# The first step's x as a product of y with a matrix of ones, all first scores ahead of the first y, and the first k-v products in block 0

## The edit

Step 0 is done in another order, and x of step 0 is made in PSUM by TensorE: each unit's y (all 128 partitions, gaps zero) is the moving operand, and a window of a matrix with two identities of 48 in it (`to_x`) is the stationary one; six fp32 matmuls of 256 columns add up the three slabs. `put_y`, the first moves and the waits on them are gone, as is `keep_warm` behind the visits. The k-v products of step 0 and the copies of the four states stand in block 0. Two of the first four q_dec are made by VectorE, w1's first piece comes and is split in three parts, w1's second piece is loaded earlier and by another queue, begin_decay(4) stands ahead of block 0, and at the end of a group its last move is issued ahead of loads.

```diff
-    VISITS = [(0, 0, None, None), (1, 1, None, None), (None, None, None, 0), (None, 2, None, None), (None, None, None, 1),
-              (None, 3, None, None), (None, None, None, 2), (None, None, None, 3),
-              (None, None, 0, None), (2, None, 1, None), (3, None, 2, None), (None, None, 3, None)]
+    VISITS = [(None, n, (), None) for n in range(UG)] + [(None, None, (), n) for n in range(UG)]
     BEFORE_MLP = len(VISITS)
+    VISITS += [(None, None, tuple(range(UG)), None), (UG, UG, (), None)]
...
-        for j in (1, 3, 4, 6, 8) if g == 0 else (0, 1, 3, 4, 5, 7, 8, 9):
+        for j in (0, 1, 3, 4, 6, 8) if g == 0 else (0, 1, 3, 4, 5, 7, 8, 9):
...
-            PREPARE_AT.update({(g, j): n + 4 for n, j in enumerate((0, 1, 2, 4, 6, 8, 10))})
+            PREPARE_AT.update({(g, j): n + 5 for n, j in enumerate((1, 2, 4, 6, 8, 10))})
...
+        def x_of(group, k):
+            return x_raw[:, k, 0:GROUPS1[group][1] if group < NG1 else N] if group else x_bank(k)
+        def x_bank(k):
+            return (turn_ps, out_ps[:, 2, :], out_ps[:, 0, :])[k][:, 0:W]
+        Z_ZERO = PAIR * D
+        to_x = act_flat[:, N:N + Z_ZERO + 192]
...
SyncE:
-                sp.dma_start(w1_staged(0), w1[:, 0:PIECE1]).then_inc(w1_loaded[0], 16)
+                for m in range(PARTS):
+                    at = slice(m * PART, (m + 1) * PART)
+                    sp.dma_start(w1_staged(0)[:, at], w1[:, at]).then_inc(first_w1_loaded[m], 16)
                 load_f(4)
+                sp.dma_start(w1_staged(1), w1[:, PIECE1:2 * PIECE1]).then_inc(w1_loaded[1], 16)
                 load_kq(4)
-                move_y(0)
-                move_y(1)
-                move_y(2)
...
+                        soon = made is not None and Unit(made).group != Unit(made + 1 if made + 1 < UNITS else 0).group
+                        if soon:
+                            move_y(made)
                         if early:
                             load_kq(turned + 3)
-                        if made is not None:
-                            if b.g == 0:
-                                load_v(made + 4)
+                        if made is not None and b.g == 0:
+                            load_v(made + 4)
+                        if made is not None and not soon:
                             move_y(made)
...
GpSimd:
-                pool.memset(y_t[:, :, :], 0.0).then_inc(slot_gaps_set, 1)
+                pool.wait_ge(gate_done, UG)
+                pool.memset(to_x, 0.0).then_inc(rows_set, 1)
...
ScalarE:
-                    if n < UG:
-                        act.copy(y[rows[1], :, :, :], banks(v)[rows[1], :, Y_COL:STATE_COL].rearrange("p r (c t) -> p c r t", c=BLOCKS)).then_inc(y_copied, 1)
+                    if n < UG:
+                        act.copy(y, banks(v)[:, :, Y_COL:STATE_COL].rearrange("p r (c t) -> p c r t", c=BLOCKS)).then_inc(y_copied, 1)
...
+                for n in range(UG):
+                    take_k(n)
+                for n in range(UG):
+                    take_y(n)
                 x_first_part(0)
-                take_state(1)
-                take_state(2)
-                take_state(3)
...
+                    if q == 0:
+                        for n in range(UG):
+                            take_state(n)
...
VectorE:
+                decay_q(0)
+                decay_q(2)
+                for n in range(UG):
+                    after_visit(score_visit[n])
+                first_w1_second_part(0)
+                first_w1_second_part(1)
+                x_second_part(0, [0])
+                first_w1_second_part(2)
+                x_second_part(0, [1, 2])
+                begin_decay(4)
                 w1_second_part(1)
...
TensorE:
+                for n in range(UG):
+                    turn(n)
                 for v in range(BEFORE_MLP):
-                    if v == 3:
-                        pe.wait_ge(scan_done, UG)
                     visit(v)
-                    keep_warm({0: 0, 1: 0, 3: 1, 5: 1, 7: 2}.get(v, 0))
-                for slot in (0, 1, 2):
-                    pe.wait_ge(y_moved[slot], 16 * moves(slot, UG))
-                    keep_warm(3)
-                pe.wait_ge(first_state_done, 2)
+                pe.wait_ge(rows_set, 1 + PAIR)
+                pe.wait_ge(scores_masked, UG)
+                for n in range(UG):
+                    wait_y(pe, n)
+                    for k in range(KC):
+                        at = Z_ZERO + k * P - n * PAIR * D
+                        if 0 <= at <= Z_ZERO + 64:
+                            first = n == 0 or at > Z_ZERO
+                            end = pe.matmul(x_bank(k), to_x[:, at:at + P], y_t[:, n, :], start=first, stop=not first)
+                            if not first:
+                                end.then_inc(x_made, 1)
```

More of the change, by code:

```diff
@@ L245, in pieces_of_pair @@
             return pieces
[L247 to L255, removed]
-        def moves(s, n):
[L259 to L266, removed]
+        MOVES = [len(pieces_of_pair(p)) for p in range(UG)]
+        def moves(s, n):
+            return sum(MOVES[m % UG] for m in range(s, n, YS) if m >= UG)
         class Unit:
@@ L288, in wait_w1, with wait_q_dec @@
         def wait_w1(eng, t):
-            eng.wait_ge(w1_split, t + 1)
+            if t:
+                eng.wait_ge(w1_split, t)
+            else:
+                eng.wait_ge(first_w1_split, PARTS)
+        def wait_q_dec(eng, n):
+            if n in (0, 2):
+                eng.wait_ge(q_dec_by_dve, n // 2 + 1)
+            else:
+                eng.wait_ge(q_dec_done, n // 2 + 1 if n < UG else n - 1)
         def wait_state(eng, n):
@@ L303, in wait_products_read @@
                 eng.wait_ge(scores_masked, scored + 1)
-            if kept is not None:
-                wait_state(eng, kept)
+            for n in kept:
+                wait_state(eng, n)
         def wait_y(eng, n):
@@ L472, in load_v, with move_y @@
                         u = Unit(n)
-                        sp.wait_ge(visit_done, max(keep_visit[n - 4], out_visit[n - 4]) + 1)
+                        sp.wait_ge(visit_done, keep_visit[n - 4] + 1)
                         for r in range(SIDES):
                             sp.dma_start(v_raw[halves[r], n % 4, :, :], v_chunks(u, r)).then_inc(v_loaded[n % 4], 16)
-                def move_y(n, pieces=slice(None)):
+                def move_y(n):
                     u = Unit(n)
                     wait_y(sp, n)
-                    wait(sp, x_split, u.group * KC)
-                    for src, slab, dst in moves_of(n)[pieces]:
+                    sp.wait_ge(x_split, u.group * KC)
+                    for src, slab, dst in pieces_of_pair(u.p):
                         sp.dma_start(x_raw[dst, slab, u.in_group], y_t[src, n % YS, :]).then_inc(y_moved[n % YS], 16)
@@ L659, in w1_first_part @@
                     pool.tensor_copy(w_hi[:, t * PIECE1:(t + 1) * PIECE1], w1_staged(t)).then_inc(first_w1_hi_done, 1)
-                for n in range(3):
+                for n in range(UG):
                     decay_k(n)
-                decay_q(0)
                 decay_q(1)
-                decay_k(3)
-                decay_q(2)
                 decay_q(3)
+                for m in range(PARTS):
+                    at = slice(m * PART, (m + 1) * PART)
+                    pool.wait_ge(first_w1_loaded[m], 16)
+                    pool.tensor_copy(w_hi[:, at], w1_staged(0)[:, at]).then_inc(first_w1_hi_done, 1)
                 for n in range(UG):
@@ L672, in _ @@
                 pool.memset(gate[:, :, :], 0.0).then_inc(gate_gaps_set, 1)
-                for t in range(AHEAD):
-                    w1_first_part(t)
+                w1_first_part(1)
+                decay_k(UG)
+                take_end(UG)
+                w1_first_part(2)
+                decay_q(UG)
                 for g in range(NG1 - 1):
@@ L741, in take_k @@
                     act.wait_ge(k_turned, n + 1)
-                    act.copy(k_rows[:, n % 2, :, :].rearrange("p c d -> p (c d)"), turn_ps[:, 0:W]).then_inc(k_rows_done, 1)
+                    act.copy(k_rows_of(n), turn_ps[:, 0:W].rearrange("p (c d) -> p c d", c=BLOCKS)).then_inc(k_rows_done, 1)
                 def take_y(n):
@@ L760, in take_y @@
                     last.then_inc(y_copied, 1)
[L762 to L768, removed]
                 def take_state(n):
@@ L774, in take_state @@
                     if n == 0:
-                        act.wait_ge(q_dec_done, UG)
-                    act.copy(by_side(state[:, n, :, :]), products_of(v)).then_inc(first_state_done, 1)
+                        for m in range(UG):
+                            wait_q_dec(act, m)
+                    act.copy(by_side(state[:, n, :, :]), products_of(v, n)).then_inc(first_state_done, 1)
                 def x_first_part(group):
@@ L785, in x_first_part @@
                         if group == 0:
-                            wait_put(act, min(k + 2, UG))
-                        if group < NG1:
```

(96 more changed lines are left out.)

106 lines of the change are left out of this document (58 added, 48 removed).

## The program it belongs to

```python
f = 1.0 / (1.0 + np.exp(-f_logit))
for t in range(S):
    state = f[:, :, t, :, None] * state + np.einsum('bhd,bhe->bhde', k[:, :, t], v[:, :, t])
    y[:, :, t] = np.einsum('bhd,bhde->bhe', q[:, :, t], state)
x = y.transpose(0, 2, 1, 3).reshape(B * S, H * D)
gate = 1.0 / (1.0 + np.exp(-(x @ w_gate)))        # 384 -> 1536
x = (gate * (x @ w_val)) @ w_out                  # 1536 -> 384
h = x @ w_in                                      # 384 -> 2048
return (h * (1.0 / (1.0 + np.exp(-1.702 * h)))) @ w_out2
```

## Where the time went without the edit

| what | before |
|---|---|
| median of 3 runs | 939.03 us (938.64 to 939.78) |
| the profiled execution | 937.35 us, its span 935.6 us |
| TensorE matmul busy | 923.4 us (99%) |
| VectorE / ScalarE / GpSimd busy | 434.8 / 328.8 / 137.1 us |
| granted TensorE clock | 1.00 in every slice |
| first matmul of block 0 | 22.28 us from the span's start |

### One profiled run, no edit

How to read it: one execution, slowest core, us unless ns; L and a number is a source line. 1 busy time by engine, 2 the same in 40 slices (tenths; PEclk the granted TensorE clock), 3 DMA queues, 4 the chain that set the end, 5 groups by cost and what they waited for, 6 DMA issues and landing times.

```text
span 935.6 us, 17906 instructions
## 1 busy us (share of the span) xinstructions
PE 923.4 (99%) x7173; PEld 773.0 (83%) x7173; DVE 434.8 (46%) x789; ACT 328.8 (35%) x709; POOL 137.1 (15%) x181
## 2 busy tenths in 40 slices
PE   8999999999999999999999999999999999999997
PEld 6899988888888888888888888888888888888886
DVE  6896565445446443553323253343443443443433
ACT  3554443333333333333234342233233332332232
POOL 6322122121112221121024410000000000000000
PEclk9999999999999999999999999999999999999999
DMA  9854332113211322320133320020200200200001
GB/s 183 219 133 90 89 77 60 44 42 79 56 46 35 90 46 46 75 47 10 60 90 97 101 68 1 4 65 1 68 1 1 68 1 0 68 1 1 34 0 37
DMA packets 108166, 52.24 MB, mean 56 GB/s; under 512 B 95472, under 2 KB 99888, under 8 KB 108080
## 3 DMA queue, kind: packets, MB, share of 16 engines
q1 hardware_dynamic: 96208, 41.56, 17.7%
q10 hardware_dynamic: 11872, 9.49, 4.0%
HBM read 37.06 MB, written 9.44 MB: 50 GB/s over the span
## 4 chain that ended last, share of the span: by engine, by line
PE 95%; DVE 2%; issue 1%; DMA 1%; SPq 0%; ACT 0%; ACTq 0%; DVEq 0%
PE up_ps L1222 17%; PE up_ps L1224 17%; PE up_ps L1223 17%; PE out_ps L1222 13%; PE out_ps L1223 12%; PE out_ps L1224 12%; PE att_ps L1182 2%; PE att_ps L1204 1%; PE turn_ps L1152 1%; PE att_ps L1193 1%; PE att_ps L1213 1%; DMA act_f<-f_t 0%; PE out_ps L1128 0%; DVE w_lo L998 0%; DVE after_prod L921 0%
## 5 line engine op out<-in xcount | busy, mean ns | idle before, releaser
L1222 PE MATMUL up_ps<-x_hi,w_hi 128*128 128x512 f32 (+1 forms) x792 | 293.3, 370 | 1.9 <-ACT act_f L829 1.0
L1224 PE MATMUL up_ps<-x_hi,w_lo 128*128 128x512 f32 (+1 forms) x792 | 292.9, 370 | 0.0
L1223 PE MATMUL up_ps<-x_lo,w_hi 128*128 128x512 f32 (+1 forms) x792 | 292.8, 370 | 0.0
L1222 PE MATMUL out_ps<-act_hi,w_hi 128*128 128x512 f32 (+1 forms) x540 | 207.6, 385 | 0.8 <-DVE act_lo L1059 0.8
L1223 PE MATMUL out_ps<-act_lo,w_hi 128*128 128x512 f32 (+1 forms) x540 | 202.7, 375 | 0.0
L1224 PE MATMUL out_ps<-act_hi,w_lo 128*128 128x512 f32 (+1 forms) x540 | 202.4, 375 | 0.0
L835 ACT CAST act_hi<-act_f 128x512 fp32r<-128x512 f32 (+1 forms) x180 | 106.5, 592 | 237.1 <-DVE act_f L1045 164.6
L1222 PEld LDWEIGHTS up_ps<-x_hi,w_hi 128*128 128x128 f32 x792 | 149.2, 188 | 28.0 <-ACT act_f L829 1.2
L1223 PEld LDWEIGHTS up_ps<-x_lo,w_hi 128*128 128x128 f32 x792 | 149.3, 188 | 25.2
L1224 PEld LDWEIGHTS up_ps<-x_hi,w_lo 128*128 128x128 f32 x792 | 149.3, 188 | 25.1
L1059 DVE TENSOR_TENSOR act_lo<-act_f,act_hi 128x512 fp32r<-128x512 f32 (+1 forms) x180 | 117.6, 653 | 77.7 <-ACT act_hi L835 77.7
(11 more groups left out here) (108 smaller groups left out, 536.7 us busy)
## 6 DMA issues: line engine op xcount, KB each, us to landing
stage<-w SPq DMA_DIRECT2D x16, 384.0 KB, 3.3
x_dram<-final SPq DMA_DIRECT2D x36, 128.0 KB, 2.7
x_raw<-x_dram SPq DMA_DIRECT2D x6, 768.0 KB, 4.7
out_t<-final SPq DMA_DIRECT2D x18, 256.0 KB, 2.1
f_raw<-f_t SPq DMA_DIRECT2D x90, 48.0 KB, 2.2
k_raw<-k_t SPq DMA_DIRECT2D x88, 48.0 KB, 2.1
q_raw<-q_t SPq DMA_DIRECT2D x88, 48.0 KB, 2.1
stage<-w ACTq DMA_DIRECT2D x7, 576.0 KB, 4.4
```

What stands on the lines that cost most here:

```text
L1222: pe.matmul(dst, w_hi[:, at:at + P], m_hi, start=first, stop=False)
L1223: pe.matmul(dst, w_hi[:, at:at + P], m_lo, start=False, stop=False)
L1224: return pe.matmul(dst, w_lo[:, at:at + P], m_hi, start=False, stop=last)
```

## A guess before measuring

TensorE, busy for 99% of the span at a granted clock of 1.00, was taken to bound the kernel. Gains of 2.8 - 1.2 + 2.2 = 3.8 us gave 935.2 us, with a range of 933.4 to 937.9 us.

## Measured

Run time stayed within half a per cent, down by 0.49%.

| | before | after |
|---|---|---|
| median | 938.78 us (6 runs, 937.96 to 939.78) | 933.93 us (6 runs, 932.92 to 935.91) |
| ratio, 95% interval | | 0.9951 (0.9938 to 0.9963) |
| the profiled execution, its span | 937.35 us, 935.6 us | 933.81 us, 932.1 us |
| TensorE matmul busy | 923.4 us | 920.3 us |
| first sigmoid of block 0 | 23.64 us | 20.29 us |

A forecast was written before the change was run, and what follows sets the result against it.

The forecast's parts named there:

- x without moves: Ahead of block 0: move and warming matmuls go, a copy of y3 and six fp32 matmuls replace them; 2.8 us won.
- the price of the k-v products: In block 0, on TensorE's path: four sets of k-v products, 0.45 us each alone, less when packed; 1.2 us lost.
- the reasons for the closed waits: Behind block 0's start: unit 4 prepared earlier, last move issued earlier, VectorE 0.9 us less in block 0; 2.2 us in all.
- Ahead of block 0: Up to the end of block 0's gate matmuls: 20.7 us against about 23.5 before, 2.8 us won.
- The six matmuls: Ahead of block 0, making x: six fp32 matmuls of 256 columns, 0.5 us each at most, 3 us in all.
- The last slab: Ahead of block 0: the last slab of x ready at 20.2 us.
- unit 4 is prepared earlier: Behind block 0's start: unit 4 prepared ahead of block 0 removes most of TensorE's 1.0 us wait for its q_dec.
- a group's last move is issued ahead of loads: At the group's end: issued ahead of 1.4 us of loads, it takes most of the 1.0 us wait for ScalarE.
- The way to the other side: Blocks 1 to 3 wait for w1, swallowing the head start; products and late sigmoid stay: 941 us; slower by over 0.2%: 0.05.

## Looking back

### Why the prediction was right, and where its steps missed

The forecast was 935.2 us (933.4 to 937.9) from 939.03 us, a gain of 3.8 us: 2.8 us ahead of block 0, less 1.2 us for the k-v products now in it, plus 2.2 us from waits closed behind it. Measured were 933.93 us and a gain of 4.85 us. The step that carries most of it, x without moves, held; two smaller ones, the price of the k-v products and the reasons for the closed waits, didn't, and the two errors nearly cancel: behind the first sigmoid they were to win 1.0 us together, and 1.2 us were won. That part of the sum came near by luck.

**The main cause is that the first x needs no moves any more.** TensorE makes it with six fp32 matmuls in 2.86 us, slab by slab, and block 0 starts at 18.36 instead of 22.28 us. With x made by copies and moves again, w1's second and third pieces loaded as in the kernel before and TensorE kept warm meanwhile, the rest of the change left in place, the kernel took 936.87 us, 1.15 us under the kernel before; with the matmuls the gain is 4.85 us. So 3.7 us hang on this part by the medians, 4.0 us by the ratios, and 3.1 us by the two profiles (block 31's sigmoid at 172.35 and 169.23 us), the earlier loads of w1 that it makes room for included. The rest of the change, its order and its preparation, is worth 0.6 to 1.15 us, and that is less certain: the ratio's interval for it reaches from 0.9985 to 1.0003.

**Ahead of block 0 (forecast 2.8 us, measured 3.35 us): right, a little small.** The six matmuls were put at 3.0 us at most and took 2.86 us. The last slab was put at 20.2 us, and its low part was there at 19.58 us. But the terms named for it don't add up to 20.2: y at 17.0 us, 0.4 us for its copy, 3 us for the matmuls, 0.4 us each for the high and the low part make 21.2 us. What the sum lacked came from two sides: the four scores and four y in a row took less than allowed, and the last y ended at 15.9 us, 1.1 us earlier; and the six matmuls began with the first units at 15.86 us, so that the copy of the last y (0.4 us) was hidden. That the old warming matmuls alone didn't hold block 0 was tried: the kernel before without them took 938.78 us against 938.02 us. Its block 0 still waited for the copies of the states and began at 21.89 us, only 0.4 us earlier (22.28 us), and TensorE's clock then fell to 0.50.

**The k-v products in block 0 (forecast -1.2 us): mis-sized, and counted twice.** They took 1.08 us of TensorE, but stand in what was a wait. With unit 4 prepared in block 0 as in the kernel before and the k-v products in it, unit 4's scores start 4.80 us behind the first sigmoid; in the kernel before, without the products, 4.79 us, of which TensorE waited 1.03 us for unit 4's decayed q. So the price of 1.2 us and the 1.0 us wait to be closed by other means were one and the same microsecond, and by these profiles the price was about nothing. The products put ahead of block 0 instead gave 934.47 us, within the spread of the changed kernel's time; there TensorE waited 1.9 us for that q, 1.24 us of it because GpSimd's product took 1.92 us and not 0.68 us.

**The waits closed behind it (forecast 2.2 us): the sum near, the reasons wrong.** The lead over the kernel before did grow by 1.2 us from block 1 to 4 and by 1.1 us at block 11, and 0.5 us were lost again at the first wide block, where the high part of x waited 1.8 us for moves that were slow to issue in that execution. But the reasons given were that unit 4 is prepared earlier and that a group's last move is issued ahead of loads. With unit 4 prepared in block 0 as in the kernel before, the kernel took 933.63 us and no wait for q came back: the k-v products had closed it, as above. With the last move behind the loads again it took 933.70 us, and 0.2 us of wait came back; block 11's sigmoid came 0.3 us later behind block 10's, not 1.0 us. Another 0.42 us of that wait was two loads that were slow to issue in the one profile of the kernel before: a second profile with the same order doesn't show them. The wait of 0.9 us for w1's low part is in both profiles where VectorE splits w1 behind the second scan for the next unit, and in none of the six where it splits w1 first, a change of order that the prediction didn't name; it was not tried by itself.

**The way to the other side (w1's pieces arrive no earlier and swallow the head start, 941 us): it didn't come.** DMA was as full as feared (0.96 from 20 to 30 us), but TensorE waited for no load of w1. Some of a head start is absorbed all the same: with x by copies and moves the first sigmoid came 4.12 us later than in the changed kernel, and block 31's 3.12 us later.

**What the prediction left out is the clock.** It took the 1.00 of the profile for granted, although the change takes warming matmuls away. Two profiles of kernels that equal the changed one up to y (one with the last move late, one with unit 4 in block 0) show 0.50 from 14 to 16 us and block 0's sigmoid at 21.51 and 21.80 us, not 20.29 us. Of the changed kernel's six runs the one with the lowest mean clock (0.995) was the slowest, 935.91 us, and the fastest, 932.92 us, had 0.999. What the dip costs at the end isn't shown: the profiled run with unit 4 in block 0 had it and took 933.63 us, the changed kernel's, without it, 933.81 us. More warming matmuls among the scores weren't tried.

### What to carry to other kernels

A shift of data to other partitions at the head of a kernel, where nothing hides a move's issue and landing, can be a product with shifted identities: here 2.86 us of matmuls, pipelined slab by slab into the next step, replaced copies and moves that put block 0 4.1 us later. Before work that moves onto the bounding engine is priced, look for a wait behind it that it may fill: 1.08 us of products cost about nothing here. A one-off wait in one profile is no evidence for the order that seems to cause it: look whether the issue or the operation in front of it took its usual time. And before warming matmuls are taken out, or a wait of TensorE is opened in an experiment, read the granted clock of each microsecond behind it, as it can cost more than the wait.

### What the runs showed of the hardware that was not expected

- In the kernel before without its last warming matmuls TensorE waited 1.6 us, with only 0.11 us of matmuls from 21 to 22 us, and then the clock fell to 0.50 for over 3 us, right when block 0 had begun. After a wait of 5.28 us, in the kernel with x by moves and w1's loads ahead of them, it stayed at 0.50 until 25 us and read 0.70 from 25 to 26 us.
- The same instructions ahead of block 0 ran with a dip of the clock to 0.50 from 14 to 16 us in two profiles (the last move late; unit 4 in block 0) and without it in that of the changed kernel, with no wait of TensorE over 0.6 us ahead of it.
- GpSimd's product of 128x256 (0.68 to 0.69 us alone) took 1.92 us beside VectorE's split of w1, which took its usual 1.35 us (starts 25.70 and 25.73 us, in the kernel with the k-v products ahead of block 0); in the changed kernel it was the other way, GpSimd 0.68 us and the split 1.86 us (24.56 and 24.60 us). One of the two lost each time, 1.2 us or 0.5 us; which one, starts so close together don't tell. The Trainium skill ("SBUF — State Buffer", section "Who interferes with whom") says that a VectorE instruction with two SBUF inputs contends with a GpSimd instruction that reads SBUF. The traces agree: 1.92 against 0.68 us, and 1.86 against 1.35 us.
- Two 48 KB loads of the same form took 0.80 us or 1.88 us to issue on SyncE's queue, and three moves 1.79 us or, in the changed kernel at 109.37 us, 3.27 us.
